# Attention, dense FFN and routed experts on one core: expert-weight splits in halves between h's halves, x turned three tiles ahead, weight loads in 2 KB pieces

## The edit

1. In the expert tiles the two halves of a weight split are issued apart, one after each half of h's transposes (VectorE) or around the first half of h's high part (ScalarE). The second half of h's high part moves to the next tile's turn on ScalarE, behind its first relu; h's last low part on VectorE comes after the scaling of y.
2. x is gathered five tiles ahead (it was four), and quartered and transposed three tiles ahead (it was two); its low part stays at two.
3. The raw weights lie in DRAM as pieces of 512 columns, so one DMA descriptor row is 2 KB where it was 8 KB. ScalarE issues the first half's next load when both halves of the split are issued, and the second half's load one tile later (`reload`).
4. In the first expert tiles the load of the second expert's w2 is issued before two relus (it was after), and its split comes after tile 4's transposes of h.
5. In the last dense block two routing steps move: `SLOTS_AT` from 11 to 12 on TensorE and `early_indices` from strip 12 to 13 on VectorE.

```diff
-EXP_AT, RANK_AT, SLOTS_AT = 3, 5, 11
+EXP_AT, RANK_AT, SLOTS_AT = 3, 5, 12
...
+        def half_of(w, p, e):
+            return w[bass.ds(e, 1), 4 * p:4 * p + 4].rearrange("o c p f -> p (o c) f")
...
             def tile(j, ahead=3):                       # SyncE
-                if ahead >= 2:
-                    x_by_quarter(j + 2)
+                if ahead >= 3:
+                    x_by_quarter(j + 3)
...
                 if more:                                # GpSimd
-                    gather(j + 4, q, pair + 2)
+                    gather(j + 5, 1 - q, pair + 2 + q)
                 scatter(j, q)
...
-            def refill(j, which, flag):                 # ScalarE
+            def refill(j, which, flag, parts):
...
-                    split_high(visit + 2, bass.ds(par, 1), which)
-                    load_next(visit + 2, which, act.value_load(expert_i[0:1, at1(visit + 3)], min_val=0, max_val=E - 1))
+                    split_high(visit + 2, bass.ds(par, 1), which, parts)
+                    if 1 in parts:
+                        load_next(visit + 2, which, next_expert(visit), 0)
+
+            def reload(j, which, flag):
+                with act.If(flag > 0):
+                    visit = act.value_load(visit_i[0:1, at1(j)], min_val=0, max_val=E - 3)
+                    load_next(visit + 2, which, next_expert(visit), 1)
...
-            def load_next(r, which, e):
+            def load_next(r, which, e, p):
                 raw_w, loaded, split, src = ((raw1, s_r1, s_w1, w1), (raw2, s_r2, s_w2, w2))[which]
-                for p in range(2):
-                    cols = slice(p * HALF // 2, (p + 1) * HALF // 2)
-                    act.wait_ge(split, 2 * r + p + 1)
-                    act.dma_start(raw_w[:, cols], src[bass.ds(e, 1), :, cols].rearrange("o p n -> (o p) n")
-                                  ).then_inc(loaded[p], 16)
+                act.wait_ge(split, 2 * r + p + 1)
+                act.dma_start(pieces(raw_w[:, p * HALF // 2:(p + 1) * HALF // 2]), half_of(src, p, e)).then_inc(loaded[p], 16)

             def tile(j, ahead=2):
-                before, after = steer(j - 1), steer(j + 1)
+                flags = [steer(j - 2), steer(j - 1), steer(j), steer(j + 1)]
                 relu(j + 1, 0)
+                h_high(j, (1,))
                 relu(j + 1, 1)
                 if ahead >= 2:
                     tile_x_high(j + 2)
-                refill(j - 1, 1, before)
-                refill(j + 1, 0, after)
-                h_high(j + 1)
+                reload(j - 2, 1, flags[0])
+                reload(j, 0, flags[2])
+                refill(j - 1, 1, flags[1], (0,))
+                refill(j + 1, 0, flags[3], (0,))
+                h_high(j + 1, (0,))
+                refill(j - 1, 1, flags[1], (1,))
+                refill(j + 1, 0, flags[3], (1,))
...
             for j in range(1, TA):
                 h_high(j)
+                if j == 3:
+                    act.wait_ge(s_gs, 1)
+                    load_both(0, 1)
                 relu(j + 1, 0)
                 relu(j + 1, 1)
                 tile_x_high(j + 2)
...
                 elif j == 3:
-                    act.wait_ge(s_gs, 1)
-                    load_next(0, 1, expert(1))
-                    load_next(1, 0, expert(2))
-                    split_high(1, 1, 1)
-                    load_next(1, 1, expert(2))
-            refill(TA, 0, steer(TA))
-            h_high(TA)
+                    load_both(1, 0)
+            h_high(TA, (0,))
+            split_high(1, 1, 1)
+            load_both(1, 1)
+            refill(TA, 0, steer(TA), (0, 1))
...
-                elif g == 12:                           # VectorE, routing in the last dense block
+                elif g == 13:
                     early_indices()
...
-            def tile(j, q, pair, sc, ahead=2):          # VectorE
+            def tile(j, q, pair, sc, ahead=3):
                 before, after = steer(j - 1), steer(j + 1)
                 if ahead >= 2:
-                    tile_x_transposed(j + 2, q, pair + 1)
                     tile_x_low(j + 2)
-                refill(j - 1, 1, before)
-                refill(j + 1, 0, after)
-                h_transposed(j + 1)
-                h_low(j + 1)
+                if ahead >= 3:
+                    tile_x_transposed(j + 3, 1 - q, pair + 1 + q)
+                h_transposed(j + 1, (0,))
+                refill(j - 1, 1, before, (0,))
+                refill(j + 1, 0, after, (0,))
+                h_low(j + 1, (0,))
+                h_transposed(j + 1, (1,))
+                refill(j - 1, 1, before, (1,))
+                refill(j + 1, 0, after, (1,))
                 scale_y(j, q, sc)
+                h_low(j + 1, (1,))
...
             scale_y(2, 0, 16)
             split_low(1, 1, 0)
             tile_x_transposed(TA + 1, 1, TA // 2)
             tile_x_low(TA + 1)
+            tile_x_transposed(TA + 2, 0, TA // 2 + 1)
+            h_transposed(TA, (0,))
+            h_low(TA, (0,))
+            h_transposed(TA, (1,))
             split_low(1, 1, 1)
             dve.wait_ge(s_tabs, 1)
-            flag = steer(TA)
-            refill(TA, 0, flag)
-            h_transposed(TA)
-            h_low(TA)
+            refill(TA, 0, steer(TA), (0, 1))
             scale_y(TA - 1, 1, 16)
+            h_low(TA, (1,))
```

More of the change, by code:

```diff
@@ L55 @@
 HALF = KD * FE
+WP = 512
 SHIFT = P.bit_length() - 1
@@ L299, in build, with pieces @@
         s_hq = [sem(f"h_half{n}_by_quarter") for n in range(2)]
+        def half_of(w, p, e):
+            return w[bass.ds(e, 1), 4 * p:4 * p + 4].rearrange("o c p f -> p (o c) f")
+        def pieces(a):
+            return a.rearrange("p (c f) -> p c f", f=WP)
         def at1(j):
@@ L415, in weight_half @@
             def weight_half(which, p, e):
-                return (w1, w2)[which][bass.ds(e, 1), :, p * HALF // 2:(p + 1) * HALF // 2].rearrange("o p n -> (o p) n")
+                return half_of((w1, w2)[which], p, e)
             def first_weights():
@@ L427, in first_weights @@
                         sp.wait_ge(s_w1, n - 1)
-                    sp.dma_start(stage[n % 2], weight_half(n // 2, n % 2, e0)).then_inc(s_r0[n % 2], 16)
+                    sp.dma_start(pieces(stage[n % 2]), weight_half(n // 2, n % 2, e0)).then_inc(s_r0[n % 2], 16)
             def one(i, half, attend, first):
@@ L468, in x_by_quarter, with tile @@
                                  x_in[t % 2][:, b * P:(b + 1) * P]).then_inc(s_xq[t % 2], 16)
-            def tile(j, ahead=2):
-                if ahead >= 2:
-                    x_by_quarter(j + 2)
+            def tile(j, ahead=3):
+                if ahead >= 3:
+                    x_by_quarter(j + 3)
                 h_by_quarter(j + 1, 0)
@@ L484, in _ @@
                     x_by_quarter(3)
-                elif 2 <= t < TA:
-                    x_by_quarter(t + 2)
+                elif t == 2:
+                    x_by_quarter(4)
+                    x_by_quarter(5)
+                elif t == 3:
+                    x_by_quarter(6)
             for j in range(TA, NT0 - 1):
@@ L493, in ending @@
                 with sp.If(n_tiles > j):
-                    tile(j - 1, 2 if j + 1 < NT else 1)
+                    tile(j - 1, 3 if j + 2 < NT else 2)
                     if j + 1 < NT:
@@ L583, in _ @@
             gather(4, 0, 2)
+            gather(5, 1, 2)
             tile(1, 1, 0)
@@ L599, in ending @@
                 with pool.If(n_tiles > j):
-                    tile(j - 1, (j - 1) % 2, (j - 1) // 2, j + 3 < NT)
+                    tile(j - 1, (j - 1) % 2, (j - 1) // 2, j + 4 < NT)
                     if j + 1 < NT:
@@ L714, in _, with split_high @@
             ffn_blocks(shifted)
-            def split_high(r, par, which):
+            def split_high(r, par, which, parts=(0, 1)):
                 raw_w, s_in, s_out, at = ((raw1, s_r1, s_hi1, 0), (raw2, s_r2, s_hi2, HALF))[which]
-                for p in range(2):
+                for p in parts:
                     act.wait_ge(s_in[p], 16 * r)
@@ L738, in relu, with h_high @@
                 act.activation(h_sb[:, n * 512:(n + 1) * 512], ps_h1[n], ACT.Relu).then_inc(s_relu, 1)
-            def h_high(t):
-                for n in range(2):
+            def h_high(t, parts=(0, 1)):
+                for n in parts:
                     act.wait_ge(s_th, 2 * t + n + 1)
@@ L777, in refill, with next_expert @@
                         act.wait_ge(s_m1, 2 * j + 2)
-                    split_high(visit + 2, bass.ds(par, 1), which)
-                    load_next(visit + 2, which, act.value_load(expert_i[0:1, at1(visit + 3)], min_val=0, max_val=E - 1))
-            def load_next(r, which, e):
-                raw_w, loaded, split, src = ((raw1, s_r1, s_w1, w1), (raw2, s_r2, s_w2, w2))[which]
-                for p in range(2):
-                    cols = slice(p * HALF // 2, (p + 1) * HALF // 2)
-                    act.wait_ge(split, 2 * r + p + 1)
```

(85 more changed lines are left out.)

## The program it belongs to

```python
attn_out = _attn_ref(q, k, v)                    # decayed linear attention, (4, 8, 768, 64)
x = attn_out.transpose(0, 2, 1, 3).reshape(3072, 512)
h = x @ moe_w_in                                 # 512 -> 2048
x = softplus(h) @ moe_w_out                      # 2048 -> 512
expert = argmax(x @ moe2_w_gate, axis=1)         # 8 experts, one for each token
for e in range(8):
    he = np.maximum(x[expert == e] @ w1[e], 0.0) # 512 -> 1024
    out[expert == e] = gate[expert == e] * (he @ w2[e])
```

## The kernel as it stood

| what | before |
|---|---|
| median time | 1022.05 us |
| time of the profiled execution | 1021.45 us |
| its span | 1019.7 us |
| TensorE matmul busy | 958.8 us (94%) |
| VectorE busy | 552.4 us (54%) |
| ScalarE busy | 441.3 us (43%) |
| mm2 matmuls (line 1541), x696 | 174.7 us, mean 409 ns, 38.8 us idle before them |
| mm1 matmuls (line 1526), x696 | 163.9 us, mean 390 ns, 0.8 us idle before them |
| split, high part (line 726, 128x2048) | 1909 ns each, x28 |
| split, low part (line 1144, 128x2048) | 2288 ns each, x28 |
| weight loads from ScalarE's queue | x32, 1024 KB each, 6.4 us to landing |
| h by quarters from SyncE's queue | x232, 64 KB each, 2.8 us to landing |
| granted TensorE clock, 700 to 720 us | 0.74 of full speed |

### Its profile

One profiled execution on the slowest core, in us unless ns is written; L12 is line 12 of the kernel. 1 busy time (PEld: TensorE's weight loads), 2 busy tenths in 40 slices (PEclk: granted clock), 3 DMA queues, 4 the chain that ended last, 5 costly groups with the idle time before them and its releaser, 6 DMA issues.

```text
span 1019.7 us, 17459 instructions
## 1 busy us (share of the span) xinstructions
PE 958.8 (94%) x5616; PEld 824.0 (81%) x5617; DVE 552.4 (54%) x1092; ACT 441.3 (43%) x756; POOL 142.6 (14%) x173
## 2 busy tenths in 40 slices
PE   6999999999999999999999989986999999989895
PEld 5888988888888888888888968864888777767673
DVE  3653464454464455455454695655444645576772
ACT  2764444444444444444444545333223333344550
POOL 3012001001001001001001002022221122111121
PEclk9999999999999999999999999998999999999997
DMA  8523211211211211211210024367444655687773
GB/s 326 191 99 126 73 42 43 71 34 53 72 40 45 70 36 52 70 38 50 65 35 17 32 67 150 105 188 267 144 132 130 190 168 186 187 258 246 241 241 108
DMA packets 80124, 119.41 MB, mean 117 GB/s; under 512 B 9775, under 2 KB 54959, under 8 KB 74417
## 3 DMA queue, kind: packets, MB, share of 16 engines
q1 hardware_dynamic: 70560, 70.21, 21.6%
q10 hardware_dynamic: 4608, 33.56, 9.3%
q0 software_dynamic: 4880, 14.69, 4.9%
HBM read 82.76 MB, written 13.89 MB: 95 GB/s over the span
## 4 chain that ended last, share of the span: by engine, by line
PE 64%; DMA 8%; DVE 8%; SPq 6%; issue 5%; ACT 4%; ACTq 3%; DVEq 1%; POOL 0%; POOLq 0%
PE ps L1428 24%; PE ps L1445 24%; SPq L458 5%; PE ps L1541 4%; PE ps L1526 4%; DMA GS<-arena 4%; PE ps L1341 3%; PE ps L1349 2%; DMA x_squares<-arena 2%; ACT W L726 2%; DVE ps L1156 2%; DVE W L1144 1%; PE ps L1366 1%; DMA arena<-w 1%; ACTq L767 1%
## 5 line engine op out<-in xcount | busy, mean ns | idle before, releaser
L1445 PE MATMUL ps<-W,GS 128*128 128x512 f32 x1152 | 281.6, 397 | 1.2 <-DVE GS L905 1.2
L1428 PE MATMUL ps<-XS,W 128*128 128x384 f32 x1536 | 279.3, 336 | 2.1 <-DVE XS L868 1.6
L1428 PEld LDWEIGHTS ps<-XS,W 128*128 128x128 f32 x1536 | 269.9, 188 | 8.1 <-DVE XS L868 1.8
L1445 PEld LDWEIGHTS ps<-W,GS 128*128 128x128 f32 x1152 | 213.6, 189 | 50.8 <-issue 3.1
L1541 PE MATMUL ps<-W,XS 128*128 (+1 forms) x696 | 174.7, 409 | 38.8 <-DVE XS L1163 38.7
L1541 PEld LDWEIGHTS ps<-W,XS 128*128 128x128 f32 x696 | 137.0, 199 | 74.0 <-issue 45.0
L901 DVE SCALAR_TENSOR_TENSOR arena<-ps,arena 128x384 f32<-128x384 f32 x128 | 71.2, 556 | 213.0 <-ACT arena L676 212.8
L1526 PE MATMUL ps<-W,XS 128*128 (+1 forms) x696 | 163.9, 390 | 0.8 <-DVE XS L1148 0.7
L672 ACT ACTIVATE arena<-ps 128x384 f32<-128x384 f32 x128 | 62.8, 491 | 228.2 <-PE ps L1428 193.6
L1526 PEld LDWEIGHTS ps<-W,XS 128*128 128x128 f32 x696 | 130.2, 188 | 28.9 <-issue 1.2
L916 DVE CUSTOM_DVE_ANT_0 arena<-arena 128x512 bf16<-128x512 f32 x168 | 116.3, 731 | 0.0
(11 more groups left out here) (166 smaller groups left out, 581.6 us busy)
## 6 DMA issues: line engine op xcount, KB each, us to landing
arena<-w ACTq DMA_DIRECT2D x32, 1024.0 KB, 6.4
GS<-arena SPq DMA_DIRECT2D x232, 64.0 KB, 2.8
x_squares<-arena SPq DMA_DIRECT2D x120, 64.0 KB, 2.4
arena<-kT SPq DMA_DIRECT2D x24, 256.0 KB, 3.0
arena<-qT SPq DMA_DIRECT2D x24, 256.0 KB, 3.3
arena<-v SPq DMA_DIRECT2D x24, 256.0 KB, 4.1
arena<-k SPq DMA_DIRECT2D x24, 256.0 KB, 4.4
x_rows<-arena SPq DMA_DIRECT2D x24, 256.0 KB, 4.7
```

The costliest lines, as they stand in the source:

```text
L1428: last = pe.matmul(ps_h[g % 2], w_in_s[a][:, g // 4, k_, (g % 4) * P:(g % 4 + 1) * P], xs[half][b][:, k_, :], start=(k_ == 0 and a + b == ...
L1445: last = pe.matmul(ps_x[s], GS[:, g % 2, a, s * P:(s + 1) * P], w_out_s[b][:, g, :], start=(g == 0 and a + b == 0), stop=(g == GF - 1 and ...
```

## Measured

Slower: a run takes 3.2% more time than it did.

The changed kernel takes 1055.45 us (median of 4 runs, 1050.72 to 1056.44) against 1021.16 us of the kernel before (median of 4 runs by then), a ratio of 1.032 with a 95% interval of 1.0277 to 1.0363: slower by about 34 us, where 25 us less were forecast. The profiled span is 1054.6 us.

What follows compares the result with a forecast made beforehand. TensorE was taken to set the expert stage's pace, waiting only for h's low part (38.7 us). Terms 8 + 13 + 3 + 2 - 1 = 25 us saved gave 997 us, 8 chances in 10 for 985 to 1011.

Steps and rivals of the forecast that it cites:

- In the refills one half of a split, not two, stands before each half of h: Refill tiles: h's transposes would queue behind less split work; with two other refill points, 13 of 21 us saved.
- the forecast's 21 us: TensorE's waits for h's low part counted at the refills: about 21 us over 12 waits, 13 expected back.
- ScalarE no longer waits inside the loads: Refill tiles: ScalarE would not be held by weight loads; part of the 13 us expected there, no size of its own.
- X's round trip leaves VectorE's queue: Refill tiles: VectorE's queue would be free of x's round trip; part of the 13 us, no size of its own.
- 8 of the 10 us at the first expert tiles: Longest wait, 10.0 us: moving the w2 split out of tile 4's way and loading earlier would save 8 us.
- The last tile's wait of about 7 us, which the change hardly touches: Last tile: wait follows relu, DMA issues and a 5.79 us landing, with no split in it; no gain expected.
- 2 us from the later slot step in the dense block: Last dense block: a 4.8 us wait goes, but the first tile's gather takes back part; 2 us net gain.
- 3 us from fewer clock drops: Expert stage: short stalls were also followed by a lower clock; fewer stalls should return about 3 us.
- 1 us for four times as many descriptors: Weight loads: a cost of 1 us for the extra descriptors, set against the gains.
- The way named for a slower end: 2 KB pieces delay SyncE and h, second-half loads come late, refill waits grow 2 us or more: 1030 us; slower 0.06.

## Review

### Why the prediction was wrong

The main cause: the new order inside the expert tiles that split weights. With that order alone put back, and everything else of the change kept, the kernel took 1007.51 us; with it, 1055.45 us. It costs 48 us, and the rest of the change is worth 15 us against the 1022 us of the kernel before.

How it costs them: before, VectorE and ScalarE split the next weights while h's quarters were on their way through the DMA, and the transposes started right after the splits. The change turns h first and splits between and behind, so the landing, the splits and ScalarE's wait for the first low split stand one behind the other, and the next relu comes after them all. From 880 us to the last tile it is 15.2 to 18.9 us from relu to relu, where the kernel before has 12.3 to 14.5, the old order with the same loads 11.5 to 13.3, and TensorE needs 10.88.

The landing itself also became longer. In those rounds the last quarter of h's first half landed 5.7 to 8.5 us after its issue; with the old order put back, and loads as large, it landed in 2.9 to 5.4 us. In the old order both loads of a refill go out ahead of h's first quarter, the later one by 2.9 to 3.6 us; in the changed kernel one goes out ahead of it and the other 1.1 to 1.6 us behind it. With the 24 later loads cut to a quarter of their bytes, and every wait kept, that quarter landed in 2.9 to 4.5 us, and the kernel took 1015.09 us. So about 40 of the 48 us arise where the loads' traffic meets the new order, which exposes h's landing and sends the loads out beside it. The two are not separate costs: with the whole loads, the old order takes 1007.51 us, less than the new order with a quarter of them.

The points of the forecast, each against what came:

- *"In the refills one half of a split, not two, stands before each half of h", worth 13 us.* This is the step that failed. It counted the splits before the transposes as a queue that h waits in, and put h's own landing at nothing: that it might come last, and that the new order might lengthen it. The trace of before shows how little there was to win. In a refill round the two splits ended at 952.7 us and the transposes followed at once, but the last quarter of h had landed only at 951.1 us (issued at 946.3, 4.8 us to landing). After, the landing came last (5.48 us of idle VectorE in one round) and the splits came on top. TensorE's waits before mm2 at the refills were 18.1 us before, since 3.2 of the forecast's 21 us stand in the first tiles; instead of shrinking by 13 us they grew to 38.7. With the last tile and slower matmuls, the stretch from 712 us to the end took 36.7 us more.
- *ScalarE no longer waits inside the loads.* It still did: the first half's load stays in the refill and waits for the first low split, which now follows h's landing; the steering reads (2.4 us) and the next relu queue behind it. Moving both loads a tile later, behind the relus, gave 14 us (1041.8 us), although the weights then came late.
- *X's round trip leaves VectorE's queue.* This part held. From 712 us on, VectorE waited 7.4 us for x's landing before the change, not at all after it, and 2.4 us with the old tile order put back. In that last kernel the stretch from the first tiles to the end took 293.1 us instead of 305.8, which is all that its profiled span gains (1007.1 us against 1019.7). X turned three tiles ahead is what remains of the change there, as the 2 KB pieces alone made no difference; no run tests it alone.
- *8 of the 10 us at the first expert tiles.* It gave about 2: the wait there was 8.2 us after and 10.0 before. The second expert's w2 load went out 11 us earlier (its second half at 686.56 us instead of 697.61), but the quarters of h that were issued beside it and beside the load after it landed 7.51 us after the last issue; then came the two splits, ScalarE's load that waits for them and its steering reads, as in the refills.
- *The last tile's wait of about 7 us, which the change hardly touches.* It grew from 7.0 to 10.1 us: two weight loads run beside that tile's h too, and its first half landed 9.94 us after the last issue.
- *2 us from the later slot step in the dense block.* Its 4.8 us wait went, and the first expert matmul came 4.9 us earlier in the profile (2.4 to 4.9 us in the six kernels with the changed dense block). But the first tiles took 3.1 us of it back, and TensorE ran on behind them only 1.8 us earlier than before (712.16 us instead of 713.95).
- *3 us from fewer clock drops.* The drops grew with the waits. The granted clock was 0.83 to 0.91 of full speed in the slices of 20 us from 900 to 1040 us (0.91 to 1.00 before, from 900 to 1000 us), and the mm2 and mm1 matmuls were busy 9.1 and 2.9 us longer.
- *1 us for four times as many descriptors.* In the kernel before, the 2 KB pieces alone make no difference (ratio 0.9989, 0.9972 to 1.0006). In the changed order they cost 8 us (1047.21 us without them).
- *The way named for a slower end*, 2 KB pieces that hold up h's transfers and waits that grow at the refills: the waits did grow and h did land late, but the pieces had 8 us in it and not the whole, and SyncE's issues stayed near 0.6 us. An end slower by over 0.5% had 6 chances in 100; it should have had more, as the trace of before showed h's landing only with the loads ahead of h's quarters, and the change moved them.

The Trainium skill, page "DMA: Bandwidth & Descriptors", section "Queues, rings and completion order", says that SyncE's and ScalarE's queues each own a ring on each of the same 16 DMA engines and no engine of their own. The trace agrees: beside loads from ScalarE's queue, transfers from SyncE's landed at 5.7 to 8.5 us, and at 2.9 to 4.5 us when the loads were cut to a quarter.

What stays open: how much of the 40 us the old order saves by hiding the landing behind the splits, and how much by sending the loads out ahead of h's quarters; it does both at once. Open too is how much of the rest, with 8 KB pieces and ScalarE not held together (1032.15 us, against 1007.51 with the old order), is h's late landing and how much is the late weights that this arrangement brings (28.4 us of ScalarE's waits). No run separates either pair.

### What to carry to other kernels

When an engine runs a long piece of independent work ahead of a step that also needs a transfer, ask what the step would wait for if that work were gone: the work may be filling the transfer's time, and moving it behind the step puts both end to end. Ask also which transfers the new order starts beside the small one: here the same loads, issued around h's quarters instead of ahead of them, went with landings of 5.7 to 8.5 us instead of 2.9 to 5.4. The profile names only the last of two releasers, so read when the other one came, or run the order back alone before taking the whole change. Parts of a change deserve a run each: here everything but the new tile order is worth 15 us, which its 48 us hid.

### What was not expected of the hardware

- A 64 KB quarter of h, from one queue, landed 5.7 to 8.5 us after its issue with one 1024 KB load from another queue issued just ahead of h's quarters and one among them, and in 2.9 to 4.5 us with loads of 256 KB in the same places. With both 1024 KB loads ahead of the quarters it took 2.9 to 5.4 us.
- Rows of 2 KB instead of 8 KB raised the packets of the loads' queue from 4608 to 16896, and their issue from 344 to 389 ns, and with the old orders they made no measurable difference to the kernel's time.
- Four steering reads on ScalarE took 2.4 us in its queue (939.35 to 941.74 us) when they came right behind a load that had waited for VectorE's split: small instructions that the busy times do not count were a seventh of the 17.5 us round.
